# Counting tokens for expert routing: 12 matmuls over two tiles each instead of 24 over one, with the flags of all experts summed

### What is the reference?

```python
cap = N // E                       # 3072 // 8 = 384
logits = x @ w_gate
order = np.argsort(-logits.flatten())
for idx in order:
    tok, e = (int(idx) // E, int(idx) % E)
    if assigned[tok] >= 0 or counts[e] >= cap:
        continue
    assigned[tok] = e
    counts[e] += 1
for e in range(E):
    mask = assigned == e
    out[mask] = np.maximum(x[mask] @ w1[e], 0.0) @ w2[e]
```

### Which lines change?

Each count matmul takes two tiles of chosen flags at once (16 columns: 8 experts of the even tile, 8 of the odd one) against a window of weights two tiles apart from the next, so that 12 matmuls do for 24. The count of an expert is then the sum of two blocks: rows 64 to 95 of the first eight columns and rows 96 to 127 of the last eight. ScalarE reads the first block and writes `383.5 - count` to a tile `room` (a new step, `room_left`); VectorE marks where the second block is at least `room`, for 32 thresholds and 8 experts, now without the maximum over experts that one instruction took together with the comparison. The matmul with ones sums the marks of all 8 experts (8 columns, not 1), and `narrow` begins with a new instruction that takes the largest of the 8 sums. In the order of the steps the matmul with ones stands two `down` calls behind the counts instead of one, and the next counts four behind it instead of five; a round keeps its six.

```diff
@@ -186,9 +186,11 @@
         above_flat = carve((FOLD - 1 + TT) * WAYS, dt=BF16)
         above = above_flat[:, (FOLD - 1) * WAYS:].rearrange("p (g w) -> p g w", w=WAYS)
         ways_at = slice(P - WAYS, P)
+        even_at = slice(P - 2 * WAYS, P - WAYS)
         counted = carve(EXPERTS, TT, dt=BF16)
         row_sure, row_maybe, filled, is_full = (carve(EXPERTS, dt=BF16) for _ in range(4))
-        flag = carve(2, dt=BF16)
+        room = carve(EXPERTS)
+        full_ways = carve(1)
         restart_tile = carve(EXPERTS, TT, dt=BF16)
         carve = carver(y_pair[:].rearrange("p b n -> p (b n)"))
         row_hot = carve(TT, P, dt=BF16)
@@ -220,6 +222,7 @@
         out_slots = [out_tile[:, i, :] for i in range(WIN - 1)] + [gate_flat[:, 0:DM]]
         turn_slots = [turned[:, i, :] for i in range(2)] + \
             [xT[:, 1].rearrange("p k n -> p (k n)")[:, i * DM:(i + 1) * DM] for i in range(TURN_SLOTS - 2)]
+        count_area = ps_k[:, 40:40 + 2 * EXPERTS]
         join_area = ps_gate[:, 0:ST * EXPERTS]
 
         f_in = [sem(f"f_in{i}") for i in range(PAIRS)]
@@ -290,6 +293,7 @@
         routed = sem("routed")
         above_ready = sem("above_ready")
         counts_done = sem("counts_done")
+        room_ready = sem("room_ready")
         flag_ready = sem("flag_ready")
         ways_done = sem("ways_done")
         chosen_ready = sem("chosen_ready")
@@ -502,9 +506,9 @@
                 at += gap
                 yield at, step, 0, 0
             for p in range(EXPERTS - 1):
-                for gap, step in ((3, "choose"), (9, "count0"), (1, "ways0"), (5, "count1"), (1, "ways1"),
-                                  (5, "count2"), (1, "ways2"), (5, "count3"), (1, "ways3"), (5, "count4"),
-                                  (1, "ways4"), (5, "rank"), (4, "fill")):
+                for gap, step in ((3, "choose"), (9, "count0"), (2, "ways0"), (4, "count1"), (2, "ways1"),
+                                  (4, "count2"), (2, "ways2"), (4, "count3"), (2, "ways3"), (4, "count4"),
+                                  (2, "ways4"), (4, "rank"), (4, "fill")):
                     at += gap
                     yield at, step[:-1] if step[-1].isdigit() else step, p, int(step[-1]) if step[-1].isdigit() else 0
             for gap, step, n in ((3, "last", 0), (6, "base", 0), (3, "slot", 0), (3, "tile", 0), (3, "hot", 0), (3, "hot", 1),
@@ -798,7 +802,7 @@
                     .then_inc(route_consts, 1)
                 nc.gpsimd.memset(ones, 1.0).then_inc(route_consts, 1)
                 nc.gpsimd.memset(above_flat[:, 0:(FOLD - 1) * WAYS], 0.0).then_inc(route_consts, 1)
-                nc.gpsimd.memset(flag, 0.0).then_inc(route_consts, 1)
+                nc.gpsimd.memset(is_full, 0.0).then_inc(route_consts, 1)
                 nc.gpsimd.memset(restart_tile, 1.0).then_inc(route_consts, 1)
                 pool.wait_ge(route_consts, 10)
                 nc.gpsimd.memset(restart_tile[:, :, 0:1], 0.0).then_inc(route_consts, 1)
@@ -1050,10 +1054,18 @@
                     nc.scalar.activation(y_rows[:, s, :], acc_banks[s][:, 0:DM], ACT.Copy).then_inc(y_rows_ready, 1)
 
 
+            def room_left(p, n):
+
+                act.wait_ge(counts_done, p * ROUNDS + n + 1)
+                nc.scalar.activation(room[ways_at], count_area[even_at, 0:EXPERTS], ACT.Copy, scale=-1.0, bias=CAP - 0.5)\
+                    .then_inc(room_ready, 1)
+
             act.wait_ge(up_done, TOKENS // BLK * FT)
             for what, *a in down_order():
                 if what == "split_g":
                     round_g(*a)
+                elif what == "route" and a[0] == "count":
+                    room_left(*a[1:])
                 elif what == "round_piece":
                     round_expert(0, *a, 0)
                 elif what == "x2":
@@ -1271,15 +1283,16 @@
 
             def flag_full(p, n):
 
-                dve.wait_ge(counts_done, p * ROUNDS + n + 1)
-                ts(is_full[ways_at], ps_k[ways_at, 0:EXPERTS], CAP - 0.5, None, ALU.is_ge, ALU.max,
-                   accum_out=flag[ways_at, 0:1]).then_inc(flag_ready, 1)
+                dve.wait_ge(room_ready, p * ROUNDS + n + 1)
+                tt(is_full[ways_at], count_area[ways_at, EXPERTS:2 * EXPERTS], room[ways_at], ALU.is_ge)\
+                    .then_inc(flag_ready, 1)
 
             def narrow(p, n):
 
                 dve.wait_ge(ways_done, p * ROUNDS + n + 1)
                 to, width = (threshold[(n + 1) % 2], WAYS + 1) if n < ROUNDS - 1 else (bounds, 2)
-                link(stt(out=to, in0=ps_k[:, 8:9].to_broadcast([P, width]), scalar=steps[:, n:n + 1],
+                link(nc.vector.tensor_reduce(full_ways, ps_k[:, 0:EXPERTS], AX.X, ALU.max))
+                link(stt(out=to, in0=full_ways.to_broadcast([P, width]), scalar=steps[:, n:n + 1],
                          in1=base[:, 0:width], op0=ALU.mult, op1=ALU.add))
                 if n < ROUNDS - 1:
                     for g in PARTS:
@@ -1633,17 +1646,18 @@
                 rnd = p * ROUNDS + n
                 if n == 0:
                     pe.wait_ge(chosen_ready, p + 1)
-                for g in range(TT):
+                for g in range(0, TT, 2):
                     for m, part in enumerate(PARTS):
                         if g == part.start:
                             pe.wait_ge(above_ready, rnd * len(PARTS) + m + 1)
-                    last = nc.tensor.matmul(ps_k[:, 0:EXPERTS], above_flat[:, g * WAYS:g * WAYS + P], counted[:, :, g],
-                                            start=g == 0, stop=g == TT - 1)
+                    last = nc.tensor.matmul(count_area, above_flat[:, (g + 1) * WAYS:(g + 1) * WAYS + P],
+                                            counted[:, :, g:g + 2].rearrange("p e g -> p g e"),
+                                            start=g == 0, stop=g == TT - 2)
                 last.then_inc(counts_done, 1)
 
             def count_ways(p, n):
                 pe.wait_ge(flag_ready, p * ROUNDS + n + 1)
-                nc.tensor.matmul(ps_k[:, 8:9], ones, flag[:, 0:1], start=True, stop=True)\
+                nc.tensor.matmul(ps_k[:, 0:EXPERTS], ones, is_full, start=True, stop=True)\
                     .then_inc(ways_done, 1)
 
             def row_bases(p):
```

### What does the profiler show before the change?

The page is one execution under the profiler, slowest core; times in us unless marked ns, Lnnn a source line. Parts: engine busy times, 40 slices in busy tenths (PEclk is TensorE's granted clock), DMA queues, the critical chain, the costliest instruction groups (busy, mean ns, idle before and its releaser), DMA issues.

```text
span 870.2 us, 16571 instructions
## 1 busy us (share of the span) xinstructions
PE 829.2 (95%) x6417; PEld 758.2 (87%) x6417; DVE 476.7 (55%) x1148; ACT 359.4 (41%) x743; POOL 226.2 (26%) x220
## 2 busy tenths in 40 slices
PE   6787999999999999999999999999999999999995
PEld 5676888878888888888999898999999999999995
DVE  7563667666666653646778877887812222222120
ACT  5544445544545533533323342332314445444431
POOL 5730000000000001210000000000025787777741
PEclk8988999999999999999999999999999999999998
DMA  8744444444454326555544544443234555545600
GB/s 232 212 133 125 127 142 141 141 142 141 150 158 152 129 83 218 177 168 144 167 136 137 156 127 124 143 121 114 64 111 154 163 159 167 172 137 164 195 30 27
DMA packets 59974, 123.68 MB, mean 142 GB/s; under 512 B 8336, under 2 KB 37392, under 8 KB 59904
## 3 DMA queue, kind: packets, MB, share of 16 engines
q1 hardware_dynamic: 49280, 80.55, 32.1%
q0 software_dynamic: 10368, 41.89, 13.2%
q10 hardware_dynamic: 256, 0.30, 0.1%
HBM read 83.37 MB, written 34.60 MB: 136 GB/s over the span
## 4 chain that ended last, share of the span: by engine, by line
PE 84%; DVE 8%; ACT 2%; issue 2%; DMA 1%; SPq 1%; POOL 0%; ACTq 0%; DVEq 0%
PE ps_h L1512 14%; PE ps_h L1514 12%; PE ps_h L1513 12%; PE ps_heads L1512 4%; PE ps_heads L1514 4%; PE ps_heads L1513 4%; PE ps_heads L1461 3%; PE ps_gate L1565 3%; PE ps_u L1512 3%; PE ps_gate L1512 3%; PE ps_u L1513 2%; PE ps_u L1514 2%; PE ps_gate L1514 2%; PE ps_gate L1513 2%; PE ps_k L1640 2%
## 5 line engine op out<-in xcount | busy, mean ns | idle before, releaser
L1512 PE MATMUL ps_h<-x_hi,w_hi 128*128 128x384 f32 x576 | 204.2, 355 | 2.4 <-DVE x_lo L1140 2.0
L1513 PE MATMUL ps_h<-x_lo,w_hi 128*128 128x384 f32 x576 | 195.5, 339 | 0.0
L1514 PE MATMUL ps_h<-x_hi,w_lo 128*128 128x384 f32 x576 | 195.4, 339 | 0.0
L1145 DVE TENSOR_TENSOR w_raw<-ps_h,w_raw 128x384 f32<-128x384 f32 x128 | 71.2, 556 | 114.7 <-ACT w_raw L948 113.3
L978 ACT ACTIVATE g_hi<-qk 128x384 fp32r<-128x384 f32 x128 | 67.1, 525 | 158.7 <-PE ps_h L1514 82.1
L1512 PEld LDWEIGHTS ps_h<-x_hi,w_hi 128*128 128x128 f32 x576 | 108.9, 189 | 27.0 <-issue 22.6
L781 POOL DMA_DIRECT2D g_kept<-w_raw x64 | 34.7, 542 | 308.5 <-DVE w_raw L1145 308.4
L1513 PEld LDWEIGHTS ps_h<-x_lo,w_hi 128*128 128x128 f32 x576 | 109.2, 190 | 0.0
L1514 PEld LDWEIGHTS ps_h<-x_hi,w_lo 128*128 128x128 f32 x576 | 109.0, 189 | 0.0
L948 ACT ACTIVATE w_raw<-ps_h 128x384 f32<-128x384 f32 x128 | 62.7, 490 | 111.0 <-PE ps_h L1514 106.9
L827 POOL TENSOR_TENSOR w_lo<-w_raw,w_hi 128x1536 fp32r<-128x1536 f32 x28 | 98.1, 3521 | 38.7 <-ACT w_hi L1022 38.6
(11 more groups left out here) (228 smaller groups left out, 1618.3 us busy)
## 6 DMA issues: line engine op xcount, KB each, us to landing
g_kept<-w_raw POOLq DMA_DIRECT2D x64, 384.0 KB, 3.0
qk<-g_kept SPq DMA_DIRECT2D x64, 384.0 KB, 3.3
w_raw<-w SPq DMA_DIRECT2D x32, 768.0 KB, 4.5
qk<-qkf SPq DMA_DIRECT2D x64, 144.0 KB, 3.2
vals<-v SPq DMA_DIRECT2D x32, 144.0 KB, 3.2
qk<-qkf SPq DMA_DIRECT2D x60, 72.0 KB, 2.1
x_rows<-cum_rel POOLq DMA_DIRECT2D x21, 192.0 KB, 4.2
xT<-y_pair SPq DMA_DIRECT2D x48, 72.0 KB, 2.8
```

Source lines behind the costliest of these rows:

```text
L1145: nc.vector.tensor_tensor(g_full[:, j % RING, :], ps_h[j % 2][:, 0:BLK], g_full[:, j % RING, :], ALU.max).then_inc(g_ready, 1)
L1512: nc.tensor.matmul(to, a_hi, b_hi, start=start, stop=False)
L1513: nc.tensor.matmul(to, a_hi, b_lo, start=False, stop=False)
L1514: last = nc.tensor.matmul(to, a_lo, b_hi, start=False, stop=stop)
```

### How fast was the old version?

| what | value |
|---|---|
| median of three runs | 873.22 us |
| profiled execution, time / span | 871.95 us / 870.2 us |
| TensorE busy, whole span | 829.2 us (95%) |
| granted TensorE clock, mean | 0.983 of full speed |
| 409 to 611 us (the routing rounds): TensorE busy | 198.58 of 202.00 us |
| 409 to 611 us: VectorE / ScalarE busy | 162.46 / 66.53 us |
| count matmuls (line 1640): number, median from start to end | 840, 175 ns |
| waits of the matmul with ones (line 1646) for the flags (line 1275), 400 to 665 us | 3.1 us, 3 times, longest 1.5 |
| chain that ended last: TensorE / VectorE | 84% / 8% |

### What did the forecast say?

TensorE was taken to bound the routing rounds: 873.2 us less 11.4 us for the removed count products gives 861.8, and 1 to 2 us of new waits bring it to 863.2 us, 8 times in 10 between 859.5 and 868.0.

### Did it help?

Change in run time: -0.34%.

The changed kernel takes 872.12 us (median of 12 runs, 868.63 to 873.75) against 874.40 us for the kernel before in the same session (12 runs). The ratio is 0.9966, with a 95% interval of 0.9952 to 0.9981: about 3.0 us faster (2.3 by the medians), where 10 us were forecast. That lies outside the stated range of 859.5 to 868.0 us and in the case "within 0.5%", which had been given a chance of 0.08. The profiled execution has a span of 870.7 us against 870.2 us before: this single pair of profiles shows no gain at all, so the stages have to be compared one by one.

What follows compares the result with a forecast made beforehand.

Steps and rivals of the forecast that it cites:

- within 0.5%: Whole kernel: time changes by no more than 0.5% either way; chance 0.08, against 0.88 faster and 0.04 slower.
- the slack behind the matmul with ones: Between the matmul with ones and the next counts: some 0.4 us left, so an undisturbed round does not wait.
- What the products cost: Count products on TensorE: 16 columns take 27 ns like 8, so twelve take 0.33 us; 35 rounds save 11.4 us.
- Waits where VectorE is full: Rounds where the first expert's weights are split: 1 to 2 us of new waits in some ten rounds.
- the fall that had been counted against the change: Where the first expert's weights are split: TensorE's clock of 0.93 before the change, worth 1.8 us over 26 us.
- The slower rival: Nearly every second of 35 rounds waits about 1 us, some with clock falls: 20 us lost, 882 us; slower chance 0.04.

### Why the gain came out at a third of the forecast

The forecast was 863.2 us (859.5 to 868.0), reckoned from 873.2 us; measured were 872.12 us against 874.40, a gain of 3.0 us by the ratio (0.9966, interval 0.9952 to 0.9981). The direction was right, the size was not. The main cause: taking 12 of 24 count products out did shorten TensorE's rounds, by 9.2 us and not by 11.4, but 4.4 us of that were given back in new pauses in front of the rank and fill products, and 2.1 us behind the rounds, because with a shorter TensorE program the fetch of a block of its instructions fell among the last stores before the gather. The step of the forecast that failed is its account of the slack behind the matmul with ones: it stopped at the next counts of the loop and put nothing for the products that stand behind the loop.

**What the products cost.** The forecast took 27 ns for a product of 16 columns, as for one of 8, and so 0.325 us per round. Eight columns went at (0.80 - 0.175) / 23 = 27 ns from start to start, sixteen at (0.54 - 0.193) / 11 = 31.5 ns. A group of counts fell from 0.65 to 0.38 us and the undisturbed round from 4.03 to 3.76 us, 0.27 us less. Over the 34 steps from the first to the last counts that is 9.2 us, where the forecast had 11.4: this term was too large by 2.2 us. With the pairing alone undone the rounds were 7.5 us longer, so the saving is real and lies on the path. The Trainium skill (TensorE: Matmul & The Clock Gate, Back-to-back issue gap) gives one figure, about 60 cycles, for single matmuls of 1 to 64 columns; by that rule 16 columns cost what 8 do, and the trace does not bear it out here.

**The slack behind the matmul with ones.** For the next counts the forecast reckoned with some 0.4 us of slack: 1.16 us, less one `down` call (0.53 us), less the maximum (0.25 us). In the undisturbed rounds of five of the seven experts 0.24 to 0.43 us were left, and the maximum cost 0.2 us, so this sum was right there, and undisturbed rounds do not wait. It does not hold for the other two experts. For them the new place of the matmul with ones puts the low part of a hidden tile (0.56 us on VectorE, which waits for ScalarE's high part) in front of the maximum and makes it 0.65 us later; the comparisons then end 0.23 us after the next counts have started, and with the weights split beside them 0.48 us after, where three rounds became 0.4 to 0.6 us longer.

**The step that was left out: the rank and fill products.** The forecast did not check what follows the fifth round. There the rank products need two row sums from VectorE, a chain longer than the comparisons. These rows show it in the same expert. Before, VectorE's sums and TensorE's matmul with ones and rank product:

```profile
576.86 0.22 DVE L1282 SCALAR_TENSOR_TENSOR xT<-ps_k,steps,xT 128x2 f32<-128x2 f32 x1 [0.48 <-PE ps_k L1646]
...
578.19 0.61 DVE L1225 TENSOR_REDUCE log_f<-xT 128x8 bf16<-128x192 bf16 x2
```

```profile
576.63 0.18 PE L1646 MATMUL ps_k<-log_f,vals 128*128 128x1 bf16 x1
579.40 0.18 PE L1651 MATMUL ps_k<-log_f,vals 128*128 128x8 bf16 x1
```

After, the same two of each, with the low part of a hidden tile in front:

```profile
575.70 0.56 DVE L1177 TENSOR_TENSOR g_lo<-qk,g_hi 128x384 fp32r<-128x384 f32 x1 [0.65 <-ACT g_hi L982]
576.29 0.17 DVE L1294 TENSOR_REDUCE log_f<-ps_k 128x1 f32<-128x8 f32 x1
...
577.83 0.61 DVE L1237 TENSOR_REDUCE log_f<-xT 128x8 bf16<-128x192 bf16 x2
```

```profile
575.41 0.18 PE L1660 MATMUL ps_k<-log_f,vals 128*128 128x8 bf16 x1
578.50 0.18 PE L1665 MATMUL ps_k<-log_f,vals 128*128 128x8 bf16 x1 [0.68 <-DVE log_f L1237]
```

Before, the sums ended at 578.80, 0.6 us ahead of the rank product at 579.40. The change takes away one `down` call (0.53 us) and adds the maximum (0.2 us), and here the low part of a hidden tile has also come in front of the maximum; the rank product waited 0.68 us. The low part stands there for two of the seven experts; where it does not, the rank product waited 0.2 us or less. Over the six gaps between experts the stretch from the last matmul with ones to the next counts sums to 70.21 us, against 6 x 10.97 = 65.82 us without a wait (the shortest such gap, seen with the new order alone): 4.4 us lost, 2.8 of them at the rank products and 1.6 at the fill products behind them. With the new order alone in the old kernel it sums to 68.70 us, so 2.9 us of the 4.4 come from the order. The other 1.5 us come from the new steps and not from the pairing: with the pairing alone undone the sum was still 70.16 us. Of the new steps the maximum explains most, for it puts the row sums 0.2 us later in each gap; the other steps were not tested apart. With the rank products one call later again, the changed kernel's rounds went from 188.72 to 186.76 us and the rank waits were all but gone. That confirms the step, but 2.9 us of the 4.4 stayed in the gaps, most of it in front of the fill products and of the next expert's counts.

**Waits where VectorE is full.** Forecast were 1 to 2 us of new waits where the first expert's weights are split, part of them by a fall of the clock. To compare, take all that the rounds lasted beyond undisturbed ones, without the loss in the gaps above. In the changed kernel this is 4.1 us, in the old kernel it was 5.8 us in the first profile and 4.3 in the second. The 1.5 us between the two old ones are one step from counts to counts of 7.21 us against 5.69, with a granted clock of 0.93 in the one stretch and 1.00 in the other: the fall that had been counted against the change struck the old kernel, by chance. So there was no net loss, where 1 to 2 us had been forecast. The variants show why. With the new order alone these waits were 2.4 us, for the second call between the counts and the matmul with ones covers a part of them; with ScalarE's step and the maximum they were 2.9, and with the pairing 4.1. So the new waits that the forecast expected did come, 1.7 us of them (2.4 to 4.1), but the new order, to which it had given no gain here, saved about as much (4.3 to 2.4). Against the first profile of the old kernel the terms are 9.2 + 1.7 - 4.4 = 6.5 us, and 6.6 us were measured between the first and the last counts; against the second 9.2 + 0.2 - 4.4 = 5.0, and 5.1 were measured.

**What the forecast could not read from the rows it used: the gather.** It took for granted that what the rounds gain reaches the end. In the kernels with 12 products whose program was otherwise unshifted, the gather started 5.47, 5.28 and 4.99 us after the last copy; in all four profiles with 24 products it was 3.23 to 3.26 us. TensorE then stood idle for 1.7 us waiting for gathered rows, behind matmuls put there to fill that gap. The instruction queue q8 carries 46 packets of 16 KB before and 43 after, three less for 840 instructions less (420 matmuls and their weight loads), so it is TensorE's program that it brings. The shorter program put one of those packets among the last stores, and the stores landed after 4.1 us instead of 1.9. With 16 small matmuls more in TensorE's idle opening, and the same work afterwards, that packet came before the stores, the stores landed after 1.9 us and the gather started 3.25 us after the copy. The Trainium skill (Runtime: NRT & Kernel Launch, Instruction fetch mechanics) says that an engine's instructions are refilled in blocks of 16 KiB, 256 instructions, while it runs, and calls the cost mostly hidden. The packet's size and the count of packets agree; the cost here was 2.1 us on the path.

**The slower rival.** It had VectorE or ScalarE's queue falling behind and TensorE waiting about 1 us in nearly every second round, 882 us. Of 28 steps from one round's counts to the next within an expert five were longer than undisturbed by over 0.1 us, and none by over 1.3 us; it did not happen.

Together: 6.6 us gained in the rounds, 2.2 us lost at the stores and 0.2 us on the way from the last counts to the last copy (the seventh expert's rank product waits too) give 4.2 us for the first pair of profiles; the second pair gives 193.83 - 188.72 - 2.05 - 0.17 = 2.9 us. The timed ratios say 3.0 and, measured again, 1.8 us (0.9979, 0.9960 to 0.9998). The first pair's larger figure is the clock's fall in the old kernel, so the 2.9 us of the second are the better measure of the change. What the spans add to that, 4.6 us lost in the first pair (0.5 us slower in all) and 2.4 us gained in the second (5.2 us faster in all), is the opening, whose length varied from 408.95 to 413.67 us between two executions of the same old kernel. In 25 timed runs that kernel took 871.38 to 877.74 us, the fastest at a mean granted clock of 0.983 and the slowest at 0.974.

### What carries over to other kernels?

When instructions move by a slot in a woven order, list every consumer behind the moved step and its slack, not only the next one of the same loop: here the loop's own next step had room in most rounds and the steps after the loop did not. Look also at what else the engine has in its list between the moved step and its consumer, for that moves too. A long engine program brings its own DMA traffic, so a shorter or longer program can move a fetch into a transfer that the end waits for; compare the landing times of the transfers on the path before the gain is booked, and try a few instructions more in an idle place. Compare kernels of this length stage by stage, for two executions of one program can differ in the opening by more than the change is worth.

### What did the runs show of the hardware?

- A matmul of 16 bfloat16 columns with 128 columns of weights went at 31.5 ns from start to start, one of 8 at 27 ns. In both the columns of one tile lie 48 bytes apart; the 16 columns are two such sets, one element apart. Whether the number of columns or their pattern makes the 4 ns was not separated.
- One instruction packet of 16 KB took 1.7 us among row stores and held 24 rows of 1.5 KB back by about 2 us, while the other 360 were done by its end.
- In the first 100 us the granted clock averaged between about 0.84 (0.81 and 0.88 in its two halves) and 0.90 (0.86 and 0.93) in two executions of one program, and the first counts moved by 4.7 us with it.
- A wait of TensorE costs more than its row says: the modelled end of a matmul lies about 0.16 us behind the start of the next one in an unbroken stream (0.34 us long, 0.18 us apart). Before the change three waits of 3.1 us in all went with 3.6 us of lost time. In the changed kernel's six gaps between experts seven waits of 2.8 us in all, and two of 0.04 us that no row lists, went with 4.4 us.
